# Attention, then two expert layers, on one core: the two halves of a value product are added on GpSimd, and one fold serves two heads

**Profile.** How to read it: one execution, slowest core, us unless ns; L and a number is a source line. 1 busy time by engine, 2 the same in 40 slices (tenths; PEclk the granted TensorE clock), 3 DMA queues, 4 the chain that set the end, 5 groups by cost and what they waited for, 6 DMA issues and landing times.

```text
span 715.5 us, 13064 instructions
## 1 busy us (share of the span) xinstructions
PE 703.4 (98%) x4028; PEld 600.6 (84%) x4028; DVE 558.3 (78%) x897; ACT 489.0 (68%) x920; POOL 327.5 (46%) x300
## 2 busy tenths in 40 slices
PE   7999999999999999999999999999999999999996
PEld 4999999999999688888888888888888888888884
DVE  8999999999997787179972353798888788888884
ACT  7888887888887748289963453766656665676663
POOL 7887797788642520000000000364555655466453
PEclk9999999999999999999999999999999999999998
DMA  4215412133062479079970000232322533334221
GB/s 138 73 42 177 166 40 61 39 109 94 24 238 105 127 237 320 0 244 353 346 291 0 0 0 28 76 103 92 113 89 88 165 99 88 95 119 139 88 82 64
DMA packets 40530, 85.05 MB, mean 119 GB/s; under 512 B 5584, under 2 KB 9840, under 8 KB 40496
## 3 DMA queue, kind: packets, MB, share of 16 engines
q1 hardware_dynamic: 37776, 77.01, 32.4%
q0 software_dynamic: 2000, 6.98, 3.0%
q10 hardware_dynamic: 720, 0.64, 0.3%
HBM read 76.82 MB, written 6.68 MB: 117 GB/s over the span
## 4 chain that ended last, share of the span: by engine, by line
PE 95%; DVE 1%; POOL 1%; issue 1%; ACT 1%; DMA 1%; POOLq 0%; DVEq 0%; ACTq 0%
PE psA L1735 18%; PE psA L1629 12%; PE psA L1435 10%; PE ps L1465 9%; PE psA L1441 8%; PE psA L1759 6%; PE psA L1760 6%; PE psA L1763 6%; PE ps L1650 4%; PE ps L1651 4%; PE ps L1656 4%; PE ps L1476 3%; PE psA L1562 2%; PE ps L1409 1%; PE ps L1441 1%
## 5 line engine op out<-in xcount | busy, mean ns | idle before, releaser
L611 POOL TENSOR_TENSOR hres<-hexp,hres 128x512 f32<-128x512 f32 x46 | 60.0, 1305 | 295.8 <-DVE hres L1361 199.1
L683 ACT ACTIVATE pTh<-psA 128x384 fp32r<-128x384 f32 x192 | 83.8, 490 | 33.2 <-PE psA L1441 31.9
L978 DVE TENSOR_TENSOR pTl<-psA,pTh 128x384 fp32r<-128x384 f32 x192 | 97.9, 551 | 10.3 <-ACT pTh L683 8.8
L971 DVE TENSOR_SCALAR_CACHE_REDUCE psA<-psA 128x768 f32<-128x768 f32 x96 | 91.8, 956 | 1.3 <-PE psA L1435 1.2
L1435 PE MATMUL psA<-K,Q 128*128 128x384 f32 x384 | 89.7, 356 | 2.4 <-ACT probs L667 1.6
L667 ACT ACTIVATE probs<-psA,negmax 128x768 f32<-128x768 f32 x96 | 87.4, 910 | 0.1
L889 ACT ACTIVATE habs<-psA 128x512 f32<-128x512 f32 x48 | 28.7, 598 | 82.0 <-PE psA L1735 81.9
L1257 DVE TENSOR_TENSOR wil<-rawi,wih 128x512 fp32r<-128x512 f32 x48 | 78.2, 1632 | 0.0
L1241 DVE SCALAR_TENSOR_TENSOR hTl<-psA,hTh 128x512 fp32r<-128x512 f32 x32 | 21.9, 685 | 66.0 <-ACT hTh L788 66.0
L614 POOL TENSOR_TENSOR hsum<-hsum,hres 128x512 f32<-128x512 f32 x46 | 69.5, 1511 | 8.2 <-POOL hres L611 8.2
L1759 PE MATMUL psA<-woh,sh 128*128 128x512 f32 x180 | 70.0, 389 | 0.0
(11 more groups left out here) (260 smaller groups left out, 1688.6 us busy)
## 6 DMA issues: line engine op xcount, KB each, us to landing
w2s<-in_moe_w SPq DMA_DIRECT2D x9, 2048.0 KB, 8.8
w1s<-in_moe_w SPq DMA_DIRECT2D x9, 2048.0 KB, 8.2
rawi<-in_moe_w_in SPq DMA_DIRECT2D x48, 256.0 KB, 2.7
rawo<-in_moe_w_out SPq DMA_DIRECT2D x48, 256.0 KB, 2.8
raw<-in_qk SPq DMA_DIRECT2D x16, 384.0 KB, 3.0
vs<-in_v SPq DMA_DIRECT2D x16, 192.0 KB, 2.4
x_rows<-X SPq DMA_DIRECT2D x1, 1728.0 KB, 6.5
x_rows<-X SPq DMA_DIRECT2D x1, 1512.0 KB, 5.5
```

What stands on the lines that cost most here:

```text
L683: nc.scalar.activation(pTh[u // TPGR % 2][:, g * TPH:(g + 1) * TPH, u % TPGR * P:(u % TPGR + 1) * P], turn_ps(s)[:, g, 0:HALF].rearrange(" ...
L971: V.tensor_scalar(psA[u % 2][:, :, 0:HALF], psA[u % 2][:, :, 0:HALF], PENALTY, PENALTY, ALU.min, ALU.min, accum_out=negmax[:, u % 4:u % 4 ...
L978: V.tensor_tensor(pTl[u // TPGR % 2][:, g * TPH:(g + 1) * TPH, cols], turn_ps(s)[:, g, 0:HALF].rearrange("p (t n) -> p t n", t=TPH), pTh[u ...
```

**Timings so far.**

| | before |
|---|---|
| median of 3 runs | 717.47 us (716.77 to 717.57) |
| profiled execution's own time | 717.43 us |
| span of its trace | 715.5 us |
| PE / VectorE / ScalarE / GpSimd busy, whole span | 98% / 78% / 68% / 46% |
| busy of 50 us, 100 to 150 us: PE / VectorE / ScalarE / GpSimd | 50.00 / 46.32 / 41.75 / 39.44 us |
| 60 to 210 us: GpSimd scaling `qs`, `raw` 64x768 | x10, 2128 ns each |
| 60 to 210 us: GpSimd subtraction, 64x768 | x11, 1846 ns each |
| 60 to 210 us: GpSimd waiting for a value product | 20.4 us, 9 times, longest 3.9 us |
| 60 to 210 us: ScalarE waiting for transposes | 22.9 us, 34 times, longest 0.9 us |
| 60 to 210 us: VectorE waiting for the high part | 6.6 us, 28 times |

**Task.**

```python
# attention: B=2, H=8, S=768, D=64, float32
mask = q_bucket[:, :, :, None] == k_bucket[:, :, None, :]   # 6 sign bits of q @ proj and k @ proj
scores = (1 / sqrt(D)) * q @ k.T
scores = where(mask, scores, -1e9)
attn = exp(scores - max(scores))
attn = attn / (sum(attn) + 1e-9)
x = attn @ v                                  # regrouped to 1536 tokens x 512
# mixture of 8 experts, one per token (argmax of x @ w_gate + bias[modality])
out[token] = gate * (relu(x @ w1[e]) @ w2[e])
# dense layer: 512 -> 2048 -> 512
g = softplus(out @ w_in);  result = g @ w_out
```

**Patch.** The values' two halves of a group leave PSUM by two ScalarE copies, each 64 partitions high, into the two planes of `oT`; GpSimd adds the planes into 64 partitions of `oT2`, the even head of a pair into the lower ones and the odd head into the upper ones. `fold_pair` then turns both heads at once, with 144 columns of `foldg` where there were 72, and `normalise_pair` divides both. The last two heads keep the old way (`fold_out`, `oT_end`). The value products of a group are issued 6, 4 and 2 in its three slots instead of 4, 4 and 4, the last 2 ahead of their slot's scores. The query is no longer scaled: the factor is applied in `row_max`, which had a spare operand, and the mask's penalty is scaled up to match; GpSimd's and VectorE's scalings go.

```diff
-        oT = [work(f"oT{i}", [P, COLS], 82944 + 1536 * i) for i in range(2)]
+        oT = [work(f"oT{i}", [P, 2, COLS], 82944 + 4608 * i) for i in range(2)]
+        oT_end = [work(f"oT_end{i}", [P, COLS], 82944 + 4608 * i) for i in range(2)]
+        oT2 = [work(f"oT2_{i}", [P, COLS], 90624 + 1536 * i) for i in range(2)]
...
             def split_qk(i, par):
 
-                wait_reg(scaled, i)
+                wait_reg(raw_in[par], (i // 2 + 1) * 16 if type(i) is int else (i - par) * 8 + 16)
                 if not (type(i) is int and i < 2):
                     wait_reg(scores_done, i * TPB - TPB)
-                pool.tensor_copy(Q1[par][0:D, :], qs[par][0:D, :]).then_inc(pool_step, 1)
-                pool.tensor_copy(Q2[par][0:D, :], qs[par][0:D, :]).then_inc(q_split, 1)
+                pool.tensor_copy(Q1[par][0:D, :], raw[par][0:D, :]).then_inc(pool_step, 1)
+                pool.tensor_copy(Q2[par][0:D, :], raw[par][0:D, :]).then_inc(q_split, 1)
                 wait_reg(pool_step, i)
                 wait_reg(q_split, i * 3 + 1)
-                pool.tensor_tensor(Q1[par][D:P, :], qs[par][0:D, :], Q1[par][0:D, :].bitcast(F32),
+                pool.tensor_tensor(Q1[par][D:P, :], raw[par][0:D, :], Q1[par][0:D, :].bitcast(F32),
                                    ALU.subtract).then_inc(q_split, 1)
...
+            def add_halves(i, par, t):
+
+                wait_reg((k_split, v_split)[t], i + 1)
+                wait_reg(oT_ready, taken(i * 2 - 4 + t))
+                if par == 0 and not (type(i) is int and i == 2):
+                    wait_reg(out_done, i - 3 + t)
+                pool.tensor_tensor(oT2[t][par * D:(par + 1) * D, :], oT[t][0:D, 0, :], oT[t][0:D, 1, :], ALU.add).then_inc(summed, 1)
+                wait_reg(summed, i * 2 - 3 + t)
 
             def prepare(i, par):
                 split_qk(i, par)
-                scale(i + 1, 1 - par)
+                if not (type(i) is int and i < 2):
+                    add_halves(i, par, 0)
                 split_v(i, par)
+                if not (type(i) is int and i < 2):
+                    add_halves(i, par, 1)
...
                 act.wait_ge(pv_done, G + 1)
-                if not (type(G) is int and G < 2):
-                    act.wait_ge(out_done, G - 1)
-                nc.scalar.activation(oT[par][:, :], last_ps if type(G) is int and G == PAIRS - 1 else ps6[:, 0:COLS],
+                if not (type(G) is int and G >= SINGLE):
+                    if not (type(G) is int and G < 2):
+                        act.wait_ge(summed, G - 1)
+                    for x in range(2):
+                        nc.scalar.activation(oT[par][0:D, x, :], ps6[x * D:(x + 1) * D, 0:COLS], ACT.Copy).then_inc(oT_ready, 1)
+                    return
+                if G < SINGLE + 2:
+                    act.wait_ge(summed, G - 1)
+                else:
+                    act.wait_ge(out_done, folded(G - 2))
+                nc.scalar.activation(oT_end[par][:, :], last_ps if type(G) is int and G == PAIRS - 1 else ps6[:, 0:COLS],
                                      ACT.Copy).then_inc(oT_ready, 1)
...
-                V.tensor_scalar(psA[u % 2][:, :, 0:HALF], psA[u % 2][:, :, 0:HALF], PENALTY, PENALTY, ALU.min, ALU.min,
+                V.tensor_scalar(psA[u % 2][:, :, 0:HALF], psA[u % 2][:, :, 0:HALF], -SCALE, PENALTY, ALU.mult, ALU.min,
                                 accum_out=negmax[:, u % 4:u % 4 + 1]).then_inc(max_done, 1)
...
+            def normalise_pair(q, t, b):
+
+                if t == 0:
+                    dve.wait_ge(den_ready, q * 2 + 2)
+                    V.reciprocal(inv[:, :], den[:, :]).then_inc(inv_ready, 1)
+                    dve.wait_ge(inv_ready, q + 1)
+                dve.wait_ge(out_done, q * 2 + t + 1)
+                n = b * TPB + t * TPGR
+                V.tensor_tensor(X.rearrange("p t (h d) -> p t h d", d=XROW)[:, n:n + TPGR, bass.ds(q * 2 - b * H, 2), :],
+                                ps7[:, 0:TPGR * XPAIR].rearrange("p (t h d) -> p t h d", h=2, d=XROW),
+                                inv.rearrange("p (h g t) -> p g t h", h=2, g=2)[:, t, :, :].unsqueeze(3).broadcast_to([P, TPGR, 2, XROW]),
+                                ALU.mult).then_inc(x_ready, 1)
...
-                    if u % TPGR == 1 and not (first and u < 7):
-                        back = (u - 7) // TPB
-                        at = j * 2 + back
-                        of = at // H if type(at) is int else b
-                        normalise(j * 4 + (u - 7) // TPGR, (u - 7) // TPGR % 4, at * XROW - of * H * XROW, of)
+                    if last and u in (2, 5):
+                        normalise_pair(j - 1, u // TPGR, b)
+                    elif u % TPB == TPGR and not first and not last:
+                        normalise_pair(j - 1, u // TPB, (j - 1) * 2 // H if type(j) is int else b)
+                    if last and u in (7, 10):
+                        normalise(SINGLE + u // TPGR - 2, u // TPGR - 2, (HEADS - 2 - b * H) * XROW, b)
...
-            V.tensor_scalar(qs[0][0:D, :], raw[0][0:D, :], -SCALE, None, ALU.mult).then_inc(first_scaled, 1)
...
-                        pe.wait_ge(oT_ready, G)
+                        pe.wait_ge(oT_ready, taken(G - 1) if type(G) is int else G * 2)
                     pe.wait_ge(pTl_ready[0], G * TPGR + TPGR)
-                for kt in range(part * 2, part * 2 + 2):
+                for kt in (range(0, 3), range(3, 5), range(5, 6))[part]:
...
+            def fold_pair(q, t):
+
+                pe.wait_ge(summed, q * 4 + 3 + t)
+                pe.wait_ge(x_ready, q * 2 + t + 1)
+                for n in range(TPGR):
+                    last = T.matmul(ps7[:, n * XPAIR:(n + 1) * XPAIR], oT2[t][:, n * P:(n + 1) * P],
+                                    foldg[:, bass.ds(q * XPAIR, XPAIR)], start=True, stop=True)
+                last.then_inc(out_done, 1)
...
+                    if u % TPGR == 0 and not (first and u < 4):
+                        values(j * 4 + u // TPGR - 2, (u // TPGR - 2) % 4, TPGR - 1)
                     if not (last and u >= 2 * TPB - 2):
                         scores(s + 2, (u + 2) % (2 * TPB), i if u % TPB < TPB - 2 else i + 1)
                     if last and u == 2 * TPB - 1:
                         transpose_probs(s, u)
-                    if not (first and u < 4):
+                    if u % TPGR and not (first and u < 4):
...
-                    if u % TPGR == 1 and not (first and u < 7):
-                        if type(j) is int and j == BODIES - 2 and u == 7:
+                    if u % TPB == TPGR and not first and not last:
+                        pe.wait_ge(bits_ready, i + 3)
+                        fold_pair(j - 1, u // TPB)
+                    if last and u in (2, 5):
+                        if u == 5:
+                            pe.wait_ge(rank0_read, 1)
+                        fold_pair(j - 1, u // TPGR)
+                    if last and u in (7, 10):
+                        if u == 10:
+                            pe.wait_ge(source0_ready, 1)
+                        fold_out(SINGLE + u // TPGR - 2, u // TPGR - 2, HEADS - 2)
...
-    for r in range(D):
-        fold_gate[r, :, r] = fold_gate[D + r, :, r] = 1.0
     for i in range(HEADS):
-        fold_gate[0:D, i, D:] = fold_gate[D:P, i, D:] = a["moe_w_gate"][i % H * D:(i % H + 1) * D]
+        for half in range(2):
+            if i >= HEADS - 2 or i % 2 == half:
+                rows = slice(half * D, (half + 1) * D)
+                fold_gate[rows, i, 0:D] = np.eye(D, dtype=np.float32)
+                fold_gate[rows, i, D:] = a["moe_w_gate"][i % H * D:(i % H + 1) * D]
```

More of the change, by code:

```diff
@@ L50 @@
 CONSTS = 4
+SINGLE = PAIRS - 4
+FOLDS = SINGLE // 2
+XPAIR = 2 * XROW
 MOE_BYTES = 139264
@@ L132, in build @@
         bound, worth, bound_k, worth_k = (hashc[:, STRIP + ROWS + n:STRIP + ROWS + n + 1] for n in range(4))
-        qs = [work(f"qs{i}", [P, S], 87552 + 3072 * i) for i in range(2)]
         X = work("X", [P, TILES, H * XROW], 105472)
@@ L169, in build @@
         sums = sb("sums", [P, SUMS])
-        den = sb("den", [P, TPB])
-        inv = sb("inv", [P, TPB])
+        den = sb("den", [P, SUMS])
+        inv = sb("inv", [P, SUMS])
         modf = sb("modf", [P, TILES])
@@ L237, in build @@
         v_in = [sem(f"v_in{i}") for i in range(2)]
-        scaled, pool_step, q_split, k_high, k_split, v_high, v_split = map(
-            sem, ("scaled", "pool_step", "q_split", "k_high", "k_split", "v_high", "v_split"))
+        pool_step, q_split, k_high, k_split, v_high, v_split = map(
+            sem, ("pool_step", "q_split", "k_high", "k_split", "v_high", "v_split"))
         z_done, bits_ready = map(sem, ("z_done", "bits_ready"))
@@ L252, in build @@
         out_done = sem("out_done")
+        summed = sem("summed")
         den_ready, inv_ready = map(sem, ("den_ready", "inv_ready"))
@@ L269, in build, with taken, folded @@
         BODIES = HEADS // 2
+        def taken(G):
```

(62 more changed lines are left out.)

23 lines of the change are left out of this document (8 added, 15 removed).

**Outcome.** The kernel now needs 0.98% more time.

The changed kernel takes 724.27 us (724.12 to 724.54, 4 runs) against 717.43 us for the kernel before on the same chip: ratio 1.0098, 95% interval 1.008 to 1.0115. It is slower by 6.8 us, and lies outside the range that was given.

What follows compares the result with a forecast made beforehand. In the attention stage PE showed no idle between 60 and 210 us, with VectorE almost level. Folds -4.9, first head -0.4 and new waiting +3 summed to -2.3 us, so 715.2 us, range 711.5 to 719.5.

Steps and rivals of the forecast that it cites:

- and it has slack: Attention stage, GpSimd: two additions per head, each half of a 1846 ns subtraction, replace its 2.1 us scaling, with slack left.
- The fold term: Folds on PE: 32 single ones (19 us) become 4 single and 14 double of about 0.85 us, 4.9 us saved.
- ScalarE's term: Attention stage: doubled copies add 0.8 to 1.0 us ScalarE work per head; 0.15 to 0.3 us new waiting, about 3 us.
- VectorE's own cycle: VectorE's work per plain attention slot, two low halves and one row maximum with read-out: about 1.95 us, against PE's 1.96.
- the 0.4 us for the first head: First head: it loses one scaling, perhaps 0.4 us saved.
- The strongest way to end slower: Both short slots fall to the transposes-ScalarE-VectorE cycle, 0.45 us per head; double fold saves only 3 us: 720 us.

**Why the prediction was wrong.**

It forecast 715.2 us from three terms: folds 4.9 us cheaper, 0.4 us off the first head, and about 3 us of new waiting behind ScalarE's copies. The kernel took 724.27 us, from 717.43. An ordinary head below is one of heads 1 to 5, 7 to 9 and 11, in which GpSimd has only its regular round to do: it splits the operands of a later head and adds the value halves of an earlier one.

**The main cause: GpSimd had no room for its two new additions per head.** By the run that cut the additions short they cost 5.1 us of the 6.8. The step that failed is the sentence that the two additions replace its 2.1 us scaling "and it has slack". The size of one was nearly right (estimated 0.92 us, measured 1.005 us), but each also brings waits for instructions of GpSimd's own, 0.34 to 0.67 us ahead of it and about 0.5 us behind it, and the prediction counted none. The scaling had started 0.09 us after the instruction ahead of it. GpSimd's timeline in the changed kernel shows the round:

```profile
99.26 0.99 POOL L547 TENSOR_TENSOR oT<-oT 64x384 f32<-64x384 f32 x1 [0.67 <-POOL K L524]
100.77 0.50 POOL L533 CAST vhl<-vs 128x384 fp32r<-128x384 f32 x1 [0.52 <-POOL oT L547]
...
102.81 1.02 POOL L547 TENSOR_TENSOR oT<-oT 64x384 f32<-64x384 f32 x1 [0.34 <-POOL vhl L535]
104.32 0.82 POOL L512 CAST Q<-raw 64x768 fp32r<-64x768 f32 x1 [0.49 <-POOL oT L547]
...
112.47 1.00 POOL L547 TENSOR_TENSOR oT<-oT 64x384 f32<-64x384 f32 x1 [0.52 <-POOL K L524]
```

From 99.26 to 112.47 us it makes one head's work in 13.2 us without waiting for a result of another engine, and PE needs 13.6. That leaves 0.4 us a head. In the kernel before, the same round took 11.5 us (99.45 to 112.94 us, less a wait of 2.00 us for a value product), so there were 2 us. The fold that needs a fresh addition comes once in two heads, in an even one; the fold of an odd head needs an addition that ended some 10 us earlier. In head 8, an ordinary one, the addition starts and the fold follows so:

```profile
126.11 1.01 POOL L547 TENSOR_TENSOR oT<-oT 64x384 f32<-64x384 f32 x1 [0.46 <-POOL K L524]
```

```profile
127.82 0.90 PE L1514 MATMUL ps<-foldg,oT 128*128 x6
```

The margin is 0.7 us (127.12 to 127.82). Whatever else GpSimd does then shows on PE: after the bias work head 6 took 14.97 us in place of 13.61, after eight small additions of logits head 10 took 15.45 in place of 13.58, and in heads 12 and 13 its two-input instructions hold up small steps of VectorE (one of 0.2 us took 1.39 us, one 1.03 us). Runs show it from both sides. With only the bias work moved to the start head 6 took 13.61 us and the kernel 723.11; with one addition per head moved ahead of the key's split 721.78. With the additions cut to 32 of 384 columns the attention stage was 5.1 us shorter, of the 5.9 us that it had lost between head 0 and head 15. The other 0.8 us is head 14, which takes 14.1 us even then, against 13.05 before; it holds two double folds where it had two single ones, and no hash. Its cause, and that of about 1 us outside the stretch (0.5 us of it ahead of head 0), are not settled.

**The fold term had the right sign and was too small.** A double fold takes 0.64 us and not 0.85, so the folds are 18.9 - (14 x 0.64 + 4 x 0.59) = 7.6 us cheaper and not 4.9. (By the prediction's own figures, 18.9 less 14.3, it would have been 4.6 us, and the forecast 715.5.) For these sizes the number of matmuls counts and hardly their columns.

**ScalarE's term was mis-sized, and with it the fold's whole gain is gone in ordinary heads.** The copies did cost 483 ns each, as expected from the 492 ns of a full one, but ordinary heads, which lose 2 x 0.59 - 0.64 = 0.54 us of folds, take 13.6 us as before. With the second copy left out they take 13.27 us. The slot with the copies takes 2.68 us where its work on PE is 2.3 us (0.78 for the scores, 1.05 for six products, 0.47 for the transposes); the prediction allowed 0.15 to 0.3 us per head. It gave that slot 2.4 us of ScalarE's work; from exponential to exponential ScalarE took 2.65 us, since the high parts start 1.01 us after the copies began, where they had started 0.38 us after the single one. (VectorE's own cycle, put at 1.95 us, took 1.80 us where it waited for nothing.) With the hash moved so that it covers the copies, a head takes 13.05 us, so the waits came to about 0.55 us a head, some 7.7 us in the 14 heads with double folds (an estimate), which is what the folds had gained. That leaves the heads in which GpSimd came late, and head 14, to make up the loss: heads 6, 10, 12, 13 and 14 are 6.1 us longer together, of 6.8 us in all. The Trainium skill, page "GPSIMD Engine Reference", section "8. Key points", says that GpSimd cannot access PSUM; no run here tries it, but by that the copies could not have been left to GpSimd.

**What the prediction did not see:** value products at 6, 4 and 2 are a good or a bad order depending on what else stands in each slot. Alone, in the kernel before, they cost 9.9 us (726.91 against 717.0), and there the six products met a fold; in the changed kernel, going back to 4, 4 and 4 cost another 5.4 us (729.65 against 724.27, on two chips on which the kernel before took 717.0 and 717.43 us). The unscaled query alone changed nothing (717.37 against 717.0): the 0.4 us for the first head did not show.

**The strongest way to end slower** that was named put 720 us on ScalarE and VectorE. The time was beyond it, through GpSimd, which it did not name.

The folds' gain can be had. With GpSimd's first addition made earlier, its extra work moved and split, and the hash put into the short slot ahead of the transposes, so that ScalarE's copies run under it, ordinary heads take 13.05 us and the kernel 715.48 us, ratio 0.9975 (0.9965 to 0.9985) to the kernel before.

**What to carry to other kernels.**

Before work is moved to an engine off the critical path, add up its round there with the waits between its own dependent instructions, and compare that with the round of the engine that paces the loop; here two additions of 1 us took the place of one scaling of 2.1 us, and 1.6 of the 2 us of slack per head still vanished, in the waits around them. Then look for everything irregular on that engine, since with slack it is free and without it each piece shows in full. In a pipeline with one buffer per stage, the place of a copy within its slot mattered as much as its length: the same two copies cost 0.5 us a head or next to nothing, depending on whether PE had a hash to do ahead of the next transposes.

**What the runs showed of the hardware.**

- ScalarE copies 64x384 from PSUM in 483 ns and 128x384 in 492 ns: half the partitions save 9 ns. Two such copies in a row hold up the next instruction for 1.01 us from their start, a single one for 0.38 us.
- Three float32 matmuls of 144 columns (two records each) occupy PE for 0.64 us, three of 72 columns for 0.59 us, both at a granted clock of 1.00.
- A GpSimd instruction that waits for the one ahead of it starts 0.17 to 0.18 us after it within a split, and 0.34 to 0.67 us after it around the additions, where the program waits on up to three semaphores.
- A VectorE instruction on 128x48 elements with two SBUF inputs, 0.20 us alone, took up to 1.79 us when it began inside a two-input instruction of GpSimd (189.86 to 191.65 in the kernel with only the value products moved, GpSimd's subtraction ending at 191.58).
